# The store of L before the loads of T, as diagonal blocks alone, and the products with T late in TensorE's iteration

### What is the reference?

```python
def _attn_ref(r, k, v, w, a, b):           # 4 x 8 heads, 768 steps, 40 dimensions
    state = np.zeros((B, H, D, D), dtype=np.float32)
    for t in range(S):
        ...
        y[:, :, t] = np.einsum('bhd,bhde->bhe', rt, state)
        Sa = np.einsum('bhde,bhe->bhd', state, at)
        state_decay = state * wt[:, :, None, :] - np.einsum('bhd,bhe->bhde', Sa, bt)
        state = state_decay + np.einsum('bhd,bhe->bhde', vt, kt)
    return y

def _moe_ref(x, w_gate, w_val, w_out, rms_g):    # 3072 tokens, 320 -> 1536 -> 320
    xn = x / np.sqrt(np.mean(x * x, axis=-1, keepdims=True) + 1e-06) * rms_g
    g = xn @ w_gate
    return g * (1.0 / (1.0 + np.exp(-g))) * (xn @ w_val) @ w_out

def _moe2_ref(x, w_gate, w1, w2):                # 8 experts, 320 -> 1024 -> 320
    P = ...                                      # softmax-like gates, normalised 8 times by rows and columns
    for e in range(E):
        out += P[:, e:e + 1] * (np.maximum(x @ w1[e], 0.0) @ w2[e])
    return out
```

### What does the change do?

L's scratch in DRAM now holds only the four diagonal blocks of each head, laid out as the solve's tile has them; the store is eight issues instead of two, and the load one instead of four. On SyncE's queue the store of L is issued ahead of the loads of T (now apart from those of Z), the load of L follows the loads of T, and the loads of Z, of a and of the weights come behind. On TensorE `make_m` moves behind `make_ruv(i, 1)` and behind the first half of the output's sum (`make_y`, whose second half is now `add_gr`); `add_mv` comes before `make_t32`, and `add_g` before `make_z12`. `make_z12` writes T's pair of banks (`p_t`) instead of L's (`p_lm`), and the waits follow. ScalarE and VectorE take their copies and masks in the matching order.

```diff
--- before.py
+++ after.py
@@ -61,14 +61,13 @@
     C1 = C + 1
     BLK = 16
     NBLK = C // BLK
-    LROW = C * C + C
     PAD = C - D
     FH = F1 // 2
     NCHK = 16
     CHECK = N * DM // P // NCHK
     W2_MIN, W2_MAX = 1.0 / 4, 4.0
 
-    l_dram = nc.dram_tensor("l_scratch", (2, 2, HH, LROW), F32, kind="Internal").ap()
+    l_dram = nc.dram_tensor("l_scratch", (2, NBLK, 2, HH, BLK, BLK), F32, kind="Internal").ap()
     t_dram = nc.dram_tensor("t_scratch", (2, NBLK, 2, HH, BLK, BLK), F32, kind="Internal").ap()
     z_dram = nc.dram_tensor("z_scratch", (2, NBLK, 2, HH, BLK, BLK), F32, kind="Internal").ap()
     y_dram = nc.dram_tensor("y_T", (DM, N), F32, kind="Internal").ap()
@@ -248,6 +247,7 @@
             sem(n) for n in ("pe_lm", "pe_bk", "pe_w", "pe_u", "pe_ut", "pe_ds", "pe_st", "pe_ruv", "pe_y", "pe_m",
                              "pe_t32", "pe_z32", "pe_m2", "pe_z12"))
         pe_mv = sem("pe_mv")
+        pe_yv = sem("pe_yv")
         pe_begun = sem("pe_begun")
         sp_begun = sem("sp_begun")
         act_begun = sem("act_begun")
@@ -414,23 +414,22 @@
             def put_l(n):
                 sp.wait_ge(lm_masked, 2 * (n + 1))
                 go()
-                wait_pos(sp, l_in_done[n % 2], 16 * NBLK * (n // 2))
+                wait_pos(sp, l_in_done[n % 2], 16 * (n // 2))
                 go()
                 for half in range(2):
-                    sp.dma_start(l_dram[n % 2, half, :, 0:C * C].rearrange("h (s t) -> s h t", t=C),
-                                 lm[n % 2][64 * half:64 * half + 64, half]).then_inc(l_out_done[n % 2], 16)
+                    for blk in range(NBLK):
+                        at = 64 * half + BLK * blk
+                        sp.dma_start(l_dram[n % 2, blk, half].rearrange("h s t -> s h t"),
+                                     lm[n % 2][at:at + BLK, half, :, BLK * blk:BLK * (blk + 1)])\
+                          .then_inc(l_out_done[n % 2], 16)
 
             def get_l(n):
-                sp.wait_ge(l_out_done[n % 2], 32 * (n // 2 + 1))
+                sp.wait_ge(l_out_done[n % 2], 32 * NBLK * (n // 2 + 1))
                 go()
                 wait_pos(sp, solve_step, SOLVE * (n - 1))
                 go()
-                rows = l_dram[n % 2].rearrange("r h x -> (r h) x")
-                for blk in range(NBLK):
-                    at = blk * (BLK * C + BLK)
-                    sp.dma_start(l_in[n % 2][2 * HH * blk:2 * HH * (blk + 1)],
-                                 rows[:, at:at + BLK * C].rearrange("q (s t) -> q s t", t=C)[:, :, 0:BLK])\
-                      .then_inc(l_in_done[n % 2], 16)
+                sp.dma_start(l_in[n % 2][:, :, :], l_dram[n % 2].rearrange("k r h s t -> (k r h) s t"))\
+                  .then_inc(l_in_done[n % 2], 16)
 
             def put_tz(n):
                 sp.wait_ge(solve_step, SOLVE * (n + 1))
@@ -441,7 +440,7 @@
                     sp.dma_start(dst[n % 2].rearrange("k r h t s -> (k r h) t s"), src[:, :, :])\
                       .then_inc(tz_out_done[n % 2], 16)
 
-            def get_tz(n):
+            def get_t(n):
                 sp.wait_ge(tz_out_done[n % 2], 32 * (n // 2 + 1))
                 go()
                 wait_pos(sp, pe_m2, n)
@@ -451,6 +450,8 @@
                         at = 64 * half + BLK * blk
                         sp.dma_start(t_m[at:at + BLK, :, slot, :], t_dram[n % 2, blk, half].rearrange("h t s -> t h s"))\
                           .then_inc(t_in_done, 16)
+
+            def get_z(n):
                 wait_pos(sp, z32_done, n)
                 go()
                 for half in range(2):
@@ -511,22 +512,25 @@
                     put_tz(i + 1)
                 if i > -3 and valid(i + 3):
                     load_x(i + 3)
-                    load_a(i + 3)
                 if valid(i - 1):
                     put_y(i - 1)
-                if valid(i + 1):
-                    get_tz(i + 1)
                 if valid(i + 2):
                     put_l(i + 2)
-                if 0 <= i < EARLY + 2:
-                    load_up(i)
+                if valid(i + 1):
+                    get_t(i + 1)
                 if valid(i + 2):
                     get_l(i + 2)
+                if valid(i + 1):
+                    get_z(i + 1)
+                if i > -3 and valid(i + 3):
+                    load_a(i + 3)
                 if valid(i + 4):
                     load_w(i + 4)
                 if 2 * (i + 4) + 1 < NCHK:
                     load_check(2 * (i + 4))
                     load_check(2 * (i + 4) + 1)
+                if 0 <= i < EARLY + 2:
+                    load_up(i)
             put_y(NC - 1)
 
             def load_down(c):
@@ -653,7 +657,7 @@
             def solve(n):
 
                 base = SOLVE * n
-                pool.wait_ge(l_in_done[n % 2], 16 * NBLK * (n // 2 + 1))
+                pool.wait_ge(l_in_done[n % 2], 16 * (n // 2 + 1))
                 if n > 0:
                     pool.wait_ge(tz_out_done[(n - 1) % 2], 32 * ((n - 1) // 2 + 1))
                 l_now = l_in[n % 2]
@@ -813,7 +817,7 @@
                 for half in range(2):
                     rows = slice(64 * half, 64 * half + 2 * BLK)
                     last = act.activation(z_f[n % 2][rows, :, 2:4, :].rearrange("p h g t -> p h (g t)"),
-                                          wide(p_lm, rows, 2 * BLK, C), ACT.Copy, scale=-1.0)
+                                          wide(p_t, rows, 2 * BLK, C), ACT.Copy, scale=-1.0)
                 last.then_inc(z12_copied, 1)
 
             def go():
@@ -839,7 +843,6 @@
             act.wait_ge(dve_set, NSET_DVE)
             for i in range(-2, NC):
                 if valid(i):
-                    copy_w(i)
                     copy_u(i)
                     copy_ut(i, 0)
                     copy_ut(i, 1)
@@ -851,6 +854,7 @@
                 if valid(i + 1):
                     load_v(i + 1)
                     copy_m2(i + 1)
+                    copy_w(i + 1)
                     copy_z12(i + 1)
                     load_r(i + 1)
 
@@ -998,7 +1002,7 @@
                 dve.wait_ge(pe_lm, 2 * n + part + 1)
                 wait_pos(dve, pe_w, n - 1)
                 if n >= 2:
-                    dve.wait_ge(l_out_done[n % 2], 32 * (n // 2))
+                    dve.wait_ge(l_out_done[n % 2], 32 * NBLK * (n // 2))
                 masked(lm[n % 2][:, :, HH // 2 * part:HH // 2 * (part + 1), :], p_lm).then_inc(lm_masked, 1)
 
             def mask_ruv(n, part):
@@ -1071,13 +1075,12 @@
                     mask_ruv(i, 0)
                 if valid(i + 3):
                     decay_whole(i + 3)
-                if valid(i + 1):
-                    mask_m(i + 1)
                 if valid(i + 3):
                     decay_before(i + 3)
                 if valid(i):
                     mask_ruv(i, 1)
                 if valid(i + 1):
+                    mask_m(i + 1)
                     close_t32(i + 1)
                     close_z32(i + 1)
                 if valid(i + 3):
@@ -1380,7 +1383,7 @@
                     pe.wait_ge(x_ready, n + 1)
                     pe.wait_ge(a_ready, n + 1)
                     wait_pos(pe, bk_copied, 2 * n)
-                    wait_pos(pe, z12_copied, n - 1)
+                    wait_pos(pe, z32_done, n - 1)
                 else:
                     pe.wait_ge(lm_masked, 2 * n + 1)
                 go()
@@ -1416,7 +1419,7 @@
                 if part == 0:
                     wait_pos(pe, y_scaled, n)
                 else:
-                    pe.wait_ge(m2_copied, n + 1)
+                    pe.wait_ge(z12_copied, n + 1)
                 go()
                 for half in range(2):
                     for j in range(4 * part, 4 * part + 4):
@@ -1502,17 +1505,22 @@
                 go()
                 for hh, half in each():
                     top, low = slice(64 * half, 64 * half + 32), slice(64 * half + 32, 64 * half + 64)
-                    last = mm(p_lm[top, at64(hh)], m2_s[low, hh, :],
+                    last = mm(p_t[top, at64(hh)], m2_s[low, hh, :],
                               z_f[n % 2][low, hh, :, :].rearrange("p g t -> p (g t)"))
                 last.then_inc(pe_z12, 1)
 
             def make_y(n):
                 pe.wait_ge(ruv_masked, 2 * n + 2)
+                go()
+                for hh, half in each():
+                    last = mm(p_u[lanes(half), by_odd(hh)], bk_s[n % 3][:, half, hh, :],
+                              ruv[:, hh // 8, hh % 2, 4 * half + hh % 8 // 2, :], start=(hh < 2), stop=False)
+                last.then_inc(pe_yv, 1)
+
+            def add_gr(n):
                 wait_pos(pe, gn_copied, n)
-                go()
-                for hh, half in each():
-                    mm(p_u[lanes(half), by_odd(hh)], bk_s[n % 3][:, half, hh, :],
-                       ruv[:, hh // 8, hh % 2, 4 * half + hh % 8 // 2, :], start=(hh < 2), stop=False)
+                pe.wait_ge(pe_yv, n + 1)
+                go()
                 for hh, half in each():
```

(24 more changed lines are left out.)

### What does the profiler show before the change?

How to read it: one execution, slowest core, us unless ns; L and a number is a source line. 1 busy time by engine, 2 the same in 40 slices (tenths; PEclk the granted TensorE clock), 3 DMA queues, 4 the chain that set the end, 5 groups by cost and what they waited for, 6 DMA issues and landing times.

```text
span 2454.6 us, 53061 instructions
## 1 busy us (share of the span) xinstructions
PE 2235.2 (91%) x22288; PEld 2030.8 (83%) x22288; DVE 736.1 (30%) x1165; ACT 444.5 (18%) x723; POOL 464.6 (19%) x684
## 2 busy tenths in 40 slices
PE   1586777885999999999999999999999999999999
PEld 1576766774888888889999999999999999999998
DVE  7354543411222222152222222222222222222222
ACT  0121211221222222201111111111111111111111
POOL 1252423113322222333030030020210300300000
PEclk9998888986999999979999999999999999999999
DMA  4655454422000000001010010010000100100000
GB/s 85 109 101 115 90 112 78 90 38 72 24 13 13 0 21 1 23 25 47 0 48 0 0 47 0 8 39 0 28 19 0 44 3 0 38 0 0 11 21 32
DMA packets 238921, 85.72 MB, mean 35 GB/s; under 512 B 205120, under 2 KB 223040, under 8 KB 238784
## 3 DMA queue, kind: packets, MB, share of 16 engines
q1 hardware_dynamic: 182480, 75.81, 13.3%
q10 hardware_dynamic: 56304, 7.87, 2.0%
HBM read 66.34 MB, written 17.30 MB: 34 GB/s over the span
## 4 chain that ended last, share of the span: by engine, by line
PE 64%; issue 13%; POOL 9%; SPq 8%; DMA 4%; DVE 1%; ACT 0%; POOLq 0%; DVEq 0%; ACTq 0%
PE pair L1617 32%; PE pair L1629 29%; POOL h_lo L716 3%; POOL tt L670 3%; POOL tt_tmp L665 3%; DMA l_scratch<-lm 2%; SPq L452 2%; PE pair L1332 1%; DMA l_in<-l_scratch 1%; SPq L479 1%; SPq L431 1%; SPq L459 1%; SPq L466 1%; SPq L411 1%; PE pair L1680 1%
## 5 line engine op out<-in xcount | busy, mean ns | idle before, releaser
L1629 PE MATMUL pair<-e_dn,h_hi 128*128 128x320 f32 x3072 | 680.8, 309 | 4.6 <-DVE h_lo L1249 4.6
L1617 PE MATMUL pair<-x_hi,e_up 128*128 (+1 forms) x1920 | 627.3, 392 | 0.0
L1629 PEld LDWEIGHTS pair<-e_dn,h_hi 128*128 128x128 f32 x3072 | 529.7, 188 | 34.8 <-issue 5.5
L1249 DVE SCALAR_TENSOR_TENSOR h_lo<-pair,h_hi 128x512 fp32r<-128x512 f32 x384 | 265.6, 692 | 961.7 <-ACT h_hi L923 961.2
L1629 PE MATMUL pair<-e_dn,h_lo 128*128 128x320 f32 x1536 | 475.1, 309 | 0.0
L1617 PE MATMUL pair<-x_lo,e_up 128*128 (+1 forms) x1152 | 454.8, 395 | 0.0
L923 ACT ACTIVATE h_hi<-pair 128x512 fp32r<-128x512 f32 x384 | 229.9, 599 | 1148.0 <-PE pair L1617 1148.0
L1617 PEld LDWEIGHTS pair<-x_hi,e_up 128*128 128x128 f32 x1920 | 362.0, 189 | 66.4
L1629 PEld LDWEIGHTS pair<-e_dn,h_lo 128*128 128x128 f32 x1536 | 288.7, 188 | 0.0
L1617 PEld LDWEIGHTS pair<-x_lo,e_up 128*128 128x128 f32 x1152 | 217.1, 188 | 33.7
L635 POOL CAST e_up<-stage 128x512 fp32r<-128x512 f32 x48 | 29.5, 615 | 858.8 <-PE pair L1629 831.2
(11 more groups left out here) (153 smaller groups left out, 2062.3 us busy)
## 6 DMA issues: line engine op xcount, KB each, us to landing
stage<-in_moe_w_dram SPq DMA_DIRECT2D x96, 128.0 KB, 2.7
stage<-in_moe_w_dram SPq DMA_DIRECT2D x64, 160.0 KB, 2.9
l_scratch<-lm SPq DMA_DIRECT2D x24, 256.0 KB, 4.1
w_ext<-in_w_T_dram SPq DMA_DIRECT2D x48, 80.0 KB
w_chk<-in_w_dram SPq DMA_DIRECT2D x16, 240.0 KB, 2.8
x_raw<-in_b_T_dram SPq DMA_DIRECT2D x24, 160.0 KB
x_raw<-in_k_T_dram SPq DMA_DIRECT2D x24, 160.0 KB
a_raw<-in_a_T_dram SPq DMA_DIRECT2D x24, 160.0 KB
```

Of the source, the lines that this page charges most:

```text
L1249: dve.scalar_tensor_tensor(out=h_lo[:, fc % 2, :], in0=h_bank[fc % 4][:, :], scalar=0.0, in1=h_hi[:, fc % 2, :].bitcast(F32), op0=ALU.max, ...
L1617: last = pe.matmul(bank[:, :], weights[:, wt, cols], x[:, xt, at], start=(i == 0), stop=(i == len(parts) - 1))
L1629: last = pe.matmul(acc_bank[j][:, 0:DM], h[:, fc % 2, cols], weights[:, part, fc, :], start=(fc == 0 and i == 0), stop=(fc == chunks - 1 a ...
```

### How long did it take before?

| | |
|---|---|
| median of 3 runs | 2460.3 us (2459.45 to 2461.04) |
| the profiled execution's own time | 2456.32 us |
| its span in the profile | 2454.6 us |
| TensorE (PE) busy, 545 to 2454 us | 1858.87 of 1909.00 us |
| PE busy, 206 to 247 us | 30.41 of 41.00 us, granted clock 0.88 |
| GpSimd (POOL) busy, 206 to 247 us | 15.13 of 41.00 us |
| VectorE (DVE) busy, 206 to 247 us | 20.78 of 41.00 us |
| ScalarE (ACT) busy, 206 to 247 us | 7.93 of 41.00 us |
| DMA share, 206 to 247 us | 0.57, at 110 GB/s |

### What happened to the run time?

Faster: a run takes 1.1% less time than it did.

The changed kernel takes 2434.5 us (median of 4 runs, 2425.95 to 2439.78), where the kernel before took 2460.7 us on the same chip: the ratio is 0.9887, with a 95% interval of 0.9854 to 0.9920. That is faster, by 26 us; 66 us were forecast, and 2434.5 lies above the range.

The account below looks back on a forecast made before the run. The prediction took GpSimd's solves with their transfers (33 us a period) and TensorE (33.15) as bounds, meeting near 33.5 us: 11 x 33.5 + 6 = 375 us against 441, 66 us less, so 2394 us, range 2372 to 2422.

Parts of the forecast that it names:

- 66 us were forecast: Attention stage: 11 periods of 33.5 us plus 6 us for GpSimd's hiccup make 375 us, against 441 before.
- not to 33.5: Attention stage: period in us where the GpSimd solve loop (33) and TensorE's loop (33.15) were to meet, from about 40.
- TensorE's floor: Attention stage: TensorE's products with T lie 33.15 us apart where it hardly waited for T (0.80 us).
- mends waits but no work: TensorE, attention stage: moving products with T late and taking T's banks shortens waits only; the floor stays 33.15 us.
- the sum: Gap between GpSimd solves: 5.5 us T, Z, x, y; 4.5 L's stores; 3 T's loads; about 4 L landing: 17 us.
- The feared cost of L's store in pieces of 64 bytes: SyncE's queue: store taking 10 us longer, with T's loads behind it, would make the period 42 us, about 2475 us total.
- The 6 us left for GpSimd's hiccup: GpSimd near 360 us: 22 us without work between two solves fits less well into a shorter gap; 6 us allowed.

### Why was the prediction wrong?

**The main cause.** The change removed TensorE's wait for T, as forecast: over eight periods of the recurrence it fell by 55 us, from 55.8 to 0.6. About 40 us came back on TensorE itself: 15 us of stalls without a cause in the trace (7.8 to 23.0), 17 us of waits for VectorE's masks (none in the list before, 17.0 after), and 9 us because the same 7968 matmuls were busy longer (246.93 to 255.84). So the period fell from 318.13 / 8 = 39.8 us to 301.06 / 8 = 37.6 us, not to 33.5. With the masks put ahead of VectorE's scans, the check's loads moved and the loads of b, k, a and r made small, all at once, the kernel took 2404.5 us at a period of 34.5 us (with the small loads it computes on other data, so it shows a cost and is no usable kernel); the time of the changed kernel was 2434.5 and the forecast 2394.

**The step that failed: the period without its wait taken as all of TensorE's time.** The prediction took 33.15 us a chunk as TensorE's floor, from a period of the kernel before in which it had waited 0.80 us for T, and said that the new order "mends waits but no work". It put at nothing what TensorE would meet once T's wait was gone: stalls, waits for masks and slower matmuls, 5 us a period. The period it read, 444.24 to 477.39 us, is one of the last and lightly loaded, but that isn't the fault. These lines are the busy time by stretch of the kernel before, a period in the middle with the wait that ended it, and the period that was read:

```profile
277.10:318.47 41.37, 31.86 (x1017) 30.23 (x1017) 21.35 (x27) 7.93 (x13) 15.85 (x34) 0.87 0.50 96
318.47 3.54 PE L1332 MATMUL pair<-t_m,lm 64*64 64x64 f32 x61 [8.04 <-DMA t_m<-t_scratch]
...
444.24:477.39 33.15, 30.61 (x1016) 28.80 (x1017) 15.05 (x16) 7.93 (x13) 9.32 (x32) 0.96 0.38 70
```

Less its wait for T, the loaded period takes 41.37 - 8.04 = 33.3 us and the light one 33.15 - 0.80 = 32.4; the seven periods with the full work give 32.3 to 33.4. So the kernel before gives this figure at either load. What it can't show is a loaded period from which T's wait has gone. With the new transfers alone and TensorE's order as before, the eight periods less their waits for T (22.1 us) come to 36.3 us each, and in the changed kernel even a light one, with 3.9 us of stalls, 0.6 of a wait for a mask and none for T, took 36.02 us:

```profile
195.21:507.46 312.25, 259.47 (x7969) 245.66 (x7969) 137.30 (x168) 61.58 (x101) 125.40 (x267) 0.87 0.45 86
...
424.92:460.94 36.02, 31.39 (x1018) 29.47 (x1017) 13.03 (x15) 7.92 (x13) 6.89 (x24) 0.94 0.33 65
```

The figure comes back when the pauses are taken away: with masks first, the check's loads moved and small loads, a period is 34.5 us, and 33.2 less its waits for T.

**Why TensorE pauses once T is there: masks.** In the old order the wait for T stood between the two ruv products, and VectorE's masks were done under it. In the new order both products and the output's sum follow each other. VectorE's queue in the changed kernel (start us, us, instruction) shows what stands ahead of each mask:

```profile
256.68 2.52 DVE L1021 TENSOR_TENSOR g_t<-g_t,whole 104x320 f32<-104x320 f32 x2
259.13 2.31 DVE L958 TENSOR_TENSOR_SCAN q_ex<-w_ext,resets 104x1040 f32<-104x1040 f32 x1
261.36 1.19 DVE L998 TENSOR_TENSOR ruv<-pair,mask 128x1024 f32<-128x1024 f32 x1
...
262.97 2.32 DVE L975 TENSOR_TENSOR_SCAN p_ex<-w_ext,resets 104x1040 f32<-104x1040 f32 x1
265.21 1.20 DVE L998 TENSOR_TENSOR ruv<-pair,mask 128x1024 f32<-128x1024 f32 x1
```

A scan of 2.3 us goes before each mask of 1.2 us, and TensorE waited 2.57 us for the first one. With the masks first these waits fell from 20.8 to 13.3 us, but the time only from 2434.5 to 2431.4: waits for T of 10.0 us took their place, and the stalls were 6 us longer. So turning the masks was not enough by itself. The busy time did not fall with one cure either. Over eight periods it was 255.84 us in the changed kernel; these are the lines with the masks first, with small loads alone, and with masks first and the check's loads moved:

```profile
188.34:495.22 306.88, 254.43 (x7968) 240.37 (x7969) 140.37 (x167) 62.31 (x102) 113.30 (x267) 0.91 0.45 87
189.52:479.30 289.78, 256.15 (x7972) 241.58 (x7969) 140.50 (x167) 62.31 (x102) 98.75 (x263) 0.89 0.36 64
188.64:490.64 302.00, 253.57 (x7969) 239.08 (x7969) 141.39 (x168) 62.18 (x102) 119.66 (x267) 0.91 0.47 89
```

With all three it was 242.05 us, at a granted clock of 0.95. The other data of the small loads did not make the matmuls faster by themselves: the second line has the same data. So each cure left pauses of the other kind, and the matmuls became faster only when both were less; which pauses brought the lower clock was not taken apart.

**Why TensorE pauses: stalls under the loads.** These are the busy times by stretch of the changed kernel ahead of a stall, in it and behind it:

```profile
320.00:324.00 4.00, 3.97 (x159) 3.69 (x155) 2.10 (x3) 1.17 (x2) 2.14 (x2) 1.00 0.55 132
324.00:329.56 5.56, 1.09 (x67) 0.95 (x62) 0.00 (x0) 1.51 (x4) 0.00 (x0) 0.77 0.77 155
329.56:333.60 4.04, 4.04 (x73) 3.76 (x74) 1.22 (x1) 0.00 (x0) 0.37 (x1) 0.50 0.26 40
```

TensorE stood still for 4.47 us in the middle of L while the DMA engines were busy to 0.77 with the loads and stores of the iteration; behind it the granted clock was 0.50, the level of 1.2 GHz, and the next 64 matmuls took 3.64 us, 1.99 elsewhere. When only the loads of b, k, a and r were made small, the stalls fell from 24.3 to 12.2 us and the longest from 4.5 to 1.3. With masks first and the check's loads moved, the same cut in the loads was worth 21 us (2425.9 to 2404.5) and took the stalls over eight periods from 23.2 to 7.8 us.

That a stall is a late block of instructions is inferred. The instruction queue brought 63 packets with 1.03 MB from 194 to 495 us, 16 KB each, one for some 253 of TensorE's 15,937 matmuls and weight loads; and a stall in the same group of matmuls came 4 or 5 matmuls earlier from chunk to chunk (18, 14, 9 and 5 of 64 were done when it came), as a boundary would whose spacing does not divide the iteration. The Trainium skill, page "Runtime: NRT & Kernel Launch", section "Instruction fetch mechanics", tells of blocks of 16 KiB or 256 instructions, which agrees with these numbers. It calls the cost of a boundary "mostly hidden"; if the stalls are such boundaries, one cost 4.47 us here, and the measurement decides. The kernel before fetched as many blocks (63) with 7.8 us of stalls; why its loads did less harm stays open.

**What was right.** The order of SyncE's queue did make T late: with the new transfers alone TensorE's waits for T over eight periods fell from 55.8 to 22.1 us, with the whole change to 0.6. In the period read, L's store was issued 7.8 us after a solve's end, 16.7 before, and the gap between solves was 20.5 us instead of 27.2; the sum had 17, with 5.5 us ahead of the store and 4.5 for its eight issues, which took 7.8 and 6.4. The feared cost of L's store in pieces of 64 bytes did not come: each of its eight parts landed 1.7 us after its issue (median), the two whole ones before 4.1 us. The 6 us left for GpSimd's hiccup (22 us without work between two solves near 360 us) were not needed: the period of TensorE around it took 38.3 us, like its neighbours, and 47.4 before.

**The two parts by themselves.** The transfers alone took 2450.4 us, where the kernel before took 2463.3, by the medians about half of the gain; the orders of the engines alone were slower, 2479.9 us, since the mask then waited for a scan, the scan for the store of y, and that store for the solve.

### What carries over to other kernels?

When one long wait is the slack under which an in-order machine hides its short ones, removing it does not give back its length: list what each other engine and queue does under the wait, and put those on the path. A period less its longest wait is a floor only for work that meets nothing else: add to it what is seen to wait or run slower when that wait is gone. Where one cure alone gains little, test the cures together as well.

### What did the runs show of the hardware?

- TensorE stalled without any wait that the trace shows, under bursts of loads: up to 4.5 us at a time, 24.3 us from 190 to 540 us of the changed kernel, 12.2 us with four of the loads cut to a sixteenth. In the kernel before it was 7.8 us.
- A pause can cost more than its length. Behind the stall of 4.47 us the granted clock was 0.50 and 64 matmuls took 3.64 us; 64 of the same form took 1.99 us at a clock of 1.00, behind a stall of 1.95 us. So not every pause is followed by the lower level. With all three cures the granted clock was 0.95 over eight periods and the busy time 242.05 us; the changed kernel had 0.89 and 255.84 us for the same matmuls.
- Neither the sum of the pauses nor the mean clock gives the busy time: over eight periods TensorE was idle for 33.6 us with small loads alone and for 34.0 with all three cures, and busy for 256.15 and 242.05 us. The kernel before had a mean clock of 0.88, idle time included, and 246.93 us.
